# Expert stage of a fused attention and mixture kernel: pairs of 128-row tiles packed at run time, against one 256-row tile per expert in a fixed order

**Trace summary.** How to read it: one execution, slowest core, us unless ns; L and a number is a source line. 1 busy time by engine, 2 the same in 40 slices (tenths; PEclk the granted TensorE clock), 3 DMA queues, 4 the chain that set the end, 5 groups by cost and what they waited for, 6 DMA issues and landing times. The chain is left out here.

```text
span 1226.7 us, 16362 instructions
## 1 busy us (share of the span) xinstructions
PE 931.1 (76%) x5844; PEld 830.3 (68%) x5845; DVE 803.8 (66%) x1332; ACT 364.7 (30%) x603; POOL 246.5 (20%) x188
## 2 busy tenths in 40 slices
PE   0002356898988998798899898989999920989987
PEld 0002246787877887687778787779888810989987
DVE  4987997898699799669979869971100040443543
ACT  4012112413513422351352243132222110432522
POOL 0515103112211311311221041131111116001001
PEclk9999999999999999998999999999999955999999
DMA  8202903003202300410230050001111164365350
GB/s 231 65 32 55 348 32 116 26 27 101 73 22 71 104 26 21 130 51 16 71 105 26 19 156 25 26 20 46 28 42 42 33 220 170 107 220 191 125 187 27
DMA packets 53426, 105.29 MB, mean 86 GB/s; under 512 B 4886, under 2 KB 44584, under 8 KB 53360
## 3 DMA queue, kind: packets, MB, share of 16 engines
q1 hardware_dynamic: 37120, 81.21, 21.1%
q10 hardware_dynamic: 13680, 18.68, 5.6%
q0 software_dynamic: 2560, 4.51, 1.0%
HBM read 83.70 MB, written 24.07 MB: 88 GB/s over the span
## 5 line engine op out<-in xcount | busy, mean ns | idle before, releaser
L807 POOL TENSOR_TENSOR s_gsb<-s_asb,s_bsb 128x384 f32<-128x384 f32 x96 | 105.9, 1103 | 621.4 <-ACT s_bsb L476 621.4
L233 PE MATMUL ps<-s_wo,s_gsb 128*128 128x384 f32 x576 | 203.9, 490 | 4.7 <-issue 4.7
L255 PE MATMUL ps<-s_qk 48*128 48x128 f32 x384 | 47.3, 328 | 173.2 <-DVE s_qk L674 107.0
L255 PEld LDWEIGHTS ps<-s_qk 48*128 48x128 f32 x384 | 35.7, 225 | 177.6 <-issue 108.4
L233 PEld LDWEIGHTS ps<-s_wo,s_gsb 128*128 128x128 f32 x576 | 108.1, 191 | 56.4 <-issue 6.0
L222 PE MATMUL ps<-s_xh,s_wah 128*128 128x384 f32 x288 | 82.8, 399 | 26.3 <-ACT s_bsb L476 15.5
L985 PE MATMUL eps<-e_xtt,e_w1s 128*128 128x128 f32 x768 | 95.0, 286 | 5.8 <-ACT e_xtt L1027 5.8
L985 PEld LDWEIGHTS eps<-e_xtt,e_w1s 128*128 128x128 f32 x768 | 92.8, 202 | 8.0 <-issue 8.0
L1154 DVE TENSOR_TENSOR e_w2l<-e_w2s,e_w2h 128x3072 fp32r<-128x3072 f32 x16 | 53.7, 3358 | 45.7 <-ACT e_w2h L1044 45.7
L474 ACT COPY s_asb<-ps 128x384 f32<-128x384 f32 x96 | 45.9, 478 | 96.8 <-PE ps L222 96.8
L222 PEld LDWEIGHTS ps<-s_xh,s_wah 128*128 128x128 f32 x288 | 51.2, 207 | 34.0 <-ACT s_bsb L476 18.8
(11 more groups left out here) (174 smaller groups left out, 2014.2 us busy)
## 6 DMA issues: line engine op xcount, KB each, us to landing
s_wo<-in_w_out ACTq DMA_DIRECT2D x95, 192.0 KB, 2.4
e_w1s<-in_w SPq DMA_DIRECT2D x8, 1536.0 KB, 6.3
e_w2s<-in_w SPq DMA_DIRECT2D x8, 1536.0 KB, 8.6
expert_rows<-s_gsb SPq DMA_DIRECT2D x1, 11194.0 KB, 37.8
s_gre<-in_are_t SPq DMA_DIRECT2D x8, 672.0 KB, 7.4
s_gim<-in_aim_t SPq DMA_DIRECT2D x8, 672.0 KB, 5.2
s_qk<-in_k_t SPq DMA_DIRECT2D x8, 672.0 KB, 7.5
s_qk<-in_q_t SPq DMA_DIRECT2D x8, 672.0 KB, 5.2
```

The source lines that it names most:

```text
L233: mm = pe.matmul(ps[:, DOWN + t, 0:DM], gsb[:, n % 2, t * P:(t + 1) * P], wo[:, n % WO_BUFS], start=(n == 0), stop=(n == NF1 - 1))
L255: mm = pe.matmul(ps[:, SC + v, pr * CH:(pr + 1) * CH], lanes(kf, pr, j, v), lanes(qf, pr, j, v), start=(c == 0), stop=(c == 1))
L807: pool.tensor_tensor(gsb[:, x % 2], asb[:, x % 2], bsb[:, x % 2], ALU.mult).then_inc(s["g_ready"], 1)
```

**Old kernel.**

| | us |
|---|---|
| runs of the kernel (three) | 1222.37, 1222.39, 1224.63; median 1222.39 |
| span of the profiled execution | 1226.7 |
| PE busy in the span | 931.1 (76%) |
| DVE busy | 803.8 (66%) |
| ACT busy | 364.7 (30%) |
| POOL busy | 246.5 (20%) |
| mean granted TensorE clock | 0.949 |

**Reference program.**

```python
x = gated_linear_attention(q, k, v, a_re, a_im)      # 4 x 8 heads, 768 steps, 48 channels
x = ((x @ w_a) * (x @ w_b)) @ w_out                  # 3072 x 384, inner 1536
do = x @ w_skip > 0                                  # tokens that are computed
e = argmax(x[do] @ w_gate, axis=1)                   # one of 8 experts each
gate = softmax(x[do] @ w_gate)[e]
for each expert e:                                   # w1: 8 x 384 x 1024, w2: 8 x 1024 x 384
    y = gate * (relu(x[mask_e] @ w1[e]) @ w2[e])
out = x;  out[do] += y
```

**Change tried.** The packed tiles become a fixed region of 3072 rows per expert in `expert_rows`, so expert `e`'s rows begin at `3072 * e`. Only the first 256 rows of each region are filled with the empty pattern, in two DMAs. Each expert gets one tile of 256 rows, in the order 0 to 7, written out without loops or registers; rows of an expert beyond 256 are handled afterwards by a loop (`overflow`) over tables. The up product is done in three rounded parts with 256 columns, nine fp32r products for each of 8 blocks, in four banks. w1 and w2 have one staging buffer each, and two buffers each for high and low parts, which ACT and DVE make in quarters, once for each expert, during the tile before. DVE hands over the slots earlier, and makes the tables (now of the overflow) after it has written gate and token number. Core of the diff (the helpers of ACT and DVE, the slot arithmetic and the overflow's bodies are left out):

```diff
-NSLOT = XT_TILES * P
+TILE = 2 * P
+REGION = N
+NSLOT = E * REGION
...
-            src = empty.rearrange("p (o r) -> p o r", o=1).to_broadcast([P, XT_TILES, ROW])
-            sp.dma_start(slots.rearrange("(n p) r -> p n r", p=P), src).then_inc(s["st_init"], 16)
+            src = empty.rearrange("p (o r) -> p o r", o=1).to_broadcast([P, E, ROW])
+            firsts = slots.rearrange("(e m) r -> m e r", e=E)
+            for t in range(TILE // P):
+                sp.dma_start(firsts[t * P:(t + 1) * P], src).then_inc(s["st_init"], 16)
...
+        Y2, XQ = 4, 6
+        BANKS = 4
+        FB = NF2 // BANKS
...
         @block.sync
...
+            load_w1(0)
+            load_w2(0)
+            for x in range(RG):
+                sp.wait_ge(s["st_row"][x], 16 * TPR)
+            load_rows(0, 0)
+            load_rows(1, REGION)
+            sp.wait_ge(s["w1_low"], BANKS)
+            load_w1(1)
+            sp.wait_ge(s["w2_low"], BANKS)
+            load_w2(1)
+            for x in range(E - 2):
+                sp.wait_ge(s["w1_low"], BANKS * (x + 2))
+                load_w1(x + 2)
+                sp.wait_ge(s["w2_low"], BANKS * (x + 2))
+                load_w2(x + 2)
+                sp.wait_ge(s["st_res"][x % 2], 32 * (x // 2 + 1))
+                load_rows(x % 2, (x + 2) * REGION)
...
         @block.tensor
...
+            def up(x, par):
+
+                pe.wait_ge(s["x_low"], 2 * x + 2)
+                if isinstance(x, int) and x == 0:
+                    pe.wait_ge(s["slots_known"], 1)
                 for f in range(NF2):
+                    bank = f // FB
+                    if f % FB == 0:
+                        pe.wait_ge(s["w1_low"], BANKS * x + bank + 1)
+                        if not isinstance(x, int) or x > 0:
+                            pe.wait_ge(s["h_low"], BANKS * (x - 1) + bank + 1)
+                    products = [(w_, x_, c) for w_, x_ in ((w1h, xth), (w1h, xtl), (w1l, xth)) for c in range(KC)]
+                    for i, (w_, x_, c) in enumerate(products):
+                        mm = pe.matmul(ps[:, bank, f % FB * TILE:(f % FB + 1) * TILE],
+                                       w_[:, par, c, f * P:(f + 1) * P], x_[:, par, c],
+                                       start=(i == 0), stop=(i == len(products) - 1))
...
+            def down(x, par):
+
+                for t in range(2):
+                    if not isinstance(x, int) or x > 0:
+                        pe.wait_ge(s["res_ready"], 2 * (x - 1) + t + 1)
+                    for f in range(NF2):
+                        if t == 0 and f % FB == 0:
+                            pe.wait_ge(s["h_low"], BANKS * x + f // FB + 1)
+                            pe.wait_ge(s["w2_low"], BANKS * x + f // FB + 1)
+                        for i, (h_, w_) in enumerate(((hh, w2h), (hh, w2l), (hl, w2h))):
+                            mm = pe.matmul(ps[:, Y2 + t, 0:DM], h_[:, f, t * P:(t + 1) * P], w_[:, par, f],
+                                           start=(f == 0 and i == 0), stop=(f == NF2 - 1 and i == 2))
...
+            turn(0, 0, 0)
+            for x in range(E):
+                up(x, x % 2)
+                if x < E - 1:
+                    turn(x + 1, (x + 1) % 2, (x + 1) // 2)
+                down(x, x % 2)
...
         @block.scalar
...
+            for x in range(E):
+                for i in range(BANKS):
+                    if x < E - 1:
+                        w1_high(x + 1, (x + 1) % 2, i)
+                    relu(x, i)
+                if x < E - 1:
+                    x_high(x + 1, (x + 1) % 2)
+                    for i in range(BANKS):
+                        w2_high(x + 1, (x + 1) % 2, i)
...
         @block.gpsimd
...
+            def send(x, par):
+                for t in range(2):
+                    pool.wait_ge(s["res_ready"], 2 * x + t + 1)
+                    if not isinstance(x, int):
+                        pool.sem_inc(s["sending"], 1)
+                    to_row = rows[:, par, t, DM + 1:DM + 2].bitcast(U32)
```

More of the change, by code:

```diff
@@ L877, in experts, with w1_piece, w2_piece, xt_parts @@
         block = ctx.enter_context(nc.Block())
[L879 to L900, removed]
+        Y2, XQ = 4, 6
+        BANKS = 4
+        FB = NF2 // BANKS
+        def w1_piece(t, i):
+            return t[:, :, i * FB * P:(i + 1) * FB * P]
+        def w2_piece(t, i):
+            return t[:, i * FB:(i + 1) * FB]
+        def xt_parts(t):
+            return ((t[:, 0:2], slice(0, 2), XQ), (t[:, 2:3], slice(0, 1), XQ + 1))
+        def xt_bank(bank, cs):
+            return ps[:, bank].rearrange("p (c t) -> p c t", t=TILE)[:, cs]
+        def overflow(eng, body):
+            eng.wait_ge(s["tables"], 3)
+            used = eng.value_load(over_used[0:1, 0:1], min_val=0, max_val=OV)
+            with eng.If(0 < used):
+                with eng.Fori(0, (OV + 1) // 2) as g:
+                    for par in range(2):
+                        with eng.If(2 * g + par < used):
+                            body(g, par, E + 2 * g + par)
         @block.sync
@@ L908, in _ @@
                 sp.dma_start(all_rows[:, g * TPR:(g + 1) * TPR, 0:DM], src).then_inc(s["ld_row"][g], 16)
[L910 to L945, removed]
@@ L1059, in _, with spilled @@
+            def spilled(g, par, x):
+                for i in range(BANKS):
+                    w1_high(x, par, i)
+                for i in range(BANKS):
+                    w2_high(x, par, i)
+                x_high(x, par)
+                for i in range(BANKS):
+                    relu(x, i)
+            overflow(act, spilled)
         @block.vector
@@ new lines, in h_low, with result @@
+            def h_low(x, bank):
+                dve.wait_ge(s["h_relu"], BANKS * x + bank + 1)
+                low, high = (w2_piece(t, bank).rearrange("p f t -> p (f t)") for t in (hl, hh))
+                dve.scalar_tensor_tensor(low, ps[:, bank], 0.0, high.bitcast(F32), ALU.max, ALU.subtract)\
+                   .then_inc(s["h_low"], 1)
+            def result(x, par, half):
+                for t in range(2):
+                    dve.wait_ge(s["y2_ready"], 2 * x + t + 1)
+                    if t == 0 and (not isinstance(x, int) or x >= 2):
+                        dve.wait_ge(s["st_res"][par], 32 * half)
+                    row = rows[:, par, t]
+                    dve.scalar_tensor_tensor(res[:, par, t], ps[:, Y2 + t, 0:DM], row[:, DM:DM + 1], row[:, 0:DM],
+                                             ALU.mult, ALU.add).then_inc(s["res_ready"], 1)
@@ L1172, in _, with spilled @@
+            def spilled(g, par, x):
+                for i in range(BANKS):
+                    w1_low(x, par, i)
+                for i in range(BANKS):
+                    w2_low(x, par, i)
+                x_low(x, par)
+                for i in range(BANKS):
+                    h_low(x, i)
+                result(x, par, g + E // 2)
+            overflow(dve, spilled)
         @block.gpsimd
```

339 lines of the change are left out of this document (169 added, 170 removed).

**Estimate beforehand.** PE's stream of records was taken as the bound: 36.4 us less there, 2.2 from an earlier start and 0.4 from the tail make 39.0, so 1222.4 - 39.0 = 1183.4, said as 1183.5 us, range 1177 to 1200.

**Outcome.** Change in run time: -2.6%.

| | before | after |
|---|---|---|
| median of the runs, us | 1223.38 (1222.37 to 1224.63, 4 runs) | 1191.85 (1189.92 to 1192.04, 4 runs) |
| span of the profiled execution, us | 1226.7 | 1188.1 |

The ratio is 0.9736 (95% interval 0.972 to 0.9752): 31.5 us faster. The time lies in the forecast range of 1177 to 1200 and 8.4 us above the forecast of 1183.5. The two profiled spans differ by 38.6 us, almost exactly the forecast 39.0. The first experiment explains most of both.

What follows compares the result with a forecast made beforehand.

Steps and rivals of the forecast that it cites:

- PE's stream: Expert stage: PE's records sum to 138.4 us, 141.9 with the cold start, against 178.3 before: 36.4 us less.
- handed over: Before the scatter: DVE has the row numbers ready at 999.5 us instead of 1004.7, 5.2 us earlier.
- DVE holds the scatter: First scatter: DVE's tables and weight parts beside POOL add 1.0 us, with ends 0 and 12.
- the forecast 2.2 us: Start of the expert stage: -5.2 hand-over, +1.0 scatter, +0.5 row load, +1.5 from rows to first up; 2.2 us earlier.
- The rival of a scatter held by DVE: First scatter: each DVE operation blocks POOL for its length, the start slips by up to 12 us, 1194; chance 0.08.
- Late rows: Row loads: results' scatter waits behind a weight load, so rows come late for transposes; 1189, at most 1198; chance 0.20.
- The cold start: PE's first work after the scatter, at about half clock: costs 3.5 us instead of 2.8.
- The step that failed: Expert stage: 178.3 us before, from one profiled execution, and its span's 4.3 us above the median carried over unchanged.
- the remaining 20: Of 178.3 us before, beyond 158.2 of PE records: cold start (2.8), turn-copy-up latencies, row waits, a clock dip.
- The main case: Whole kernel, no rival coming true: 1178 to 1190 us, chance 0.62.
- The scaling: Up product: 256-column fp32r record priced from the 384-column one, 174 x 256/384 = 116 ns.
- The tail: From the last down to the end: 6.1 us instead of 6.5, without a loop's registers; 0.4 less.

Runs made afterwards that it cites:

- The first experiment: The kernel before, unedited, profiled again: median 1223.79 us beside 1223.46, ratio 1.0; the profiled execution took 1222.51.
- run 5: The changed kernel again, no edit: 1189.34 us beside 1223.09 for the kernel before, ratio 0.9713.
- experiment 11: The changed kernel with DVE's low parts of the first expert's w1 made after the scatter landed: 1188.62 us beside 1224.82, one execution.
- experiment 3: The changed kernel with DVE's overflow tables made ahead of gate and token numbers, as before: 1194.73 us beside 1223.46, ratio 0.9774.
- Experiments 2: The changed kernel with the up product in full float32 instead of three rounded parts: 1204.64 us beside 1223.46, ratio 0.9851.
- Experiment 7: The changed kernel with each up product in two halves of 128 columns, 144 records per tile: 1266.32 us beside 1223.09, one execution.
- experiment 10: The kernel before with its DRAM buffer of scattered rows declared as large as after the change: 1224.04 us beside 1224.82, ratio 1.0.
- experiment 8: The changed kernel with 896 rows of each region filled instead of 256, 11.1 MB: 1190.95 us beside 1223.09, ratio 0.9741.
- experiment 4: The changed kernel with 40 dummy products on PE ahead of the first rows: 1189.91 us beside 1223.46.
- experiment 12: The changed kernel with PE dummy products (50 and five), first w1 low parts behind the scatter, w2's behind the rows' low part: 1188.59 us, ratio 0.9716.
- experiment 9: The changed kernel with w1's load for the third to eighth expert held back one tile: 1270.29 us beside 1224.82, one execution.

**Why the prediction was right, and where it was 8 us off.**

**Right by its own steps.** The bound is PE's stream and it closes: 143.6 us from the first up (1037.54) to the end of the last down, where 141.9 were forecast. The row numbers are handed over 5.4 us earlier (5.2 forecast), DVE holds the scatter for 1.3 us (1.0 forecast; 1.6 in run 5), and the first up comes 49.7 us after the stage's start, against 52.0 in experiment 1 and in the first profile alike: the forecast 2.2 us. w1 is issued 8.8 us after an up's start (8.9 forecast), w2 14.4 (15.1), the second half of the results 19.1 (19.0). The rival of a scatter held by DVE was right in kind and small: 1.3 us and not 12, and experiment 11 shows the cause. The Trainium skill, "SBUF — State Buffer" (section "SBUF: two separate sides"), has the port pair that DVE and POOL share as an exclusive lock that is held for the whole of an instruction. In the first profile a step lost at most 0.46 us to DVE's operations of 0.95, and in the worst of all profiles 0.76 (1.73 instead of 0.97, experiment 3). So POOL was never held for all of DVE's work; what held it is not shown. Late rows exist as that rival said, in one tile, for 0.2 us. The cold start cost 2.7 us in up and half a microsecond in the transposes (3.5 forecast). Experiments 2 and 3 take one support away each and lose 13 and about 4 us.

**The step that failed** is the one that set the sum against the one profiled execution: "Of 178.3 us between the first up (1041.84) and the end (1220.17)", and with it "the median of the runs is 4.3 below that span, and I carry the difference over". That took the execution's extra time to lie outside the stage. It lay inside: experiment 1 has 171.5 us for the same stretch. 6.8 us of the forecast gain were the long waits and clock dips of that execution, the very terms named as "the remaining 20". Against experiment 1, the gain from first up to last down is 171.5 - 143.6 = 27.9 us instead of 36.4: 16.7 from up ((10.72 - 8.63) x 8) and 11.2 from waits and latencies. The spans agreed with the forecast because both contained the same long execution, and beyond that by luck: of the 38.6 us, the stage gave 36.5, 2.5 less than forecast, and 2.05 lay ahead of it, for which the prediction has no term.

Luck has a part in the range, too. The main case, without any rival, had 1178 to 1190, and 1191.85 lies just above it. The range reached to 1200 to hold late rows and a held scatter, which cost 0.2 and 1.3 us here; what carried the time up there is the step that failed.

**Terms that were mis-sized.** A record of 256 columns costs 119.9 ns instead of 116: 72 x 8 x 3.9 ns = 2.2 us. The scaling took the whole 174 ns of the 384-column record in proportion to the columns. The two measured widths fit another sum: from 256 to 384 columns a record grows by 54 ns, 0.42 ns for each column, or one column in each cycle of 2.4 GHz; that leaves about 13 ns at both widths which do not shrink with the columns, and 13 + 107 gives the 120. Experiment 7's 111 ns at 128 columns lies above that line (66), so a second bound holds there. That is a fit to three widths and not a tested rule. The rule of the Trainium skill, "TensorE: Matmul & The Clock Gate" (section "Back-to-back issue gap"), N/2.4 + 2.5 ns, which it gives for an isolated product, is 109 at 256 columns. The trace disagrees for these records (120), and agrees with it for one half of a float32 record (108). The tail is 6.9 us (1181.15 to 1188.1) instead of 6.1; experiment 1 has 6.5 and run 5 6.6, so the change gained nothing there.

**What came on top.** In the three profiles with the stage of before (the first, runs 1 and 10) the stage starts at 989.9, 990.7 and 992.1 us; in the eleven built on the change it starts at 986.4 to 991.3, 988.2 in the mean. On average that is 2.7 us earlier, though the two groups touch. Part of it is there at the very beginning: the first constants land 8.8 to 10.3 us after their issue in the eleven, and 11.0 to 11.3 in the three, and the change does not touch that load. The size of the DRAM buffer is not the cause (experiment 10), nor is the amount filled (9.8 us in experiment 8), though the filling may add up to a microsecond later on. What it is stays open. With 29.7 us in the stage (230.0 to 200.3), 2 to 3 ahead of it, and chips and executions that scatter by a few, the 31.5 and 33.7 us of the medians are accounted for.

**What to carry to other kernels.**

A profile is one execution: before a forecast is set against its stretches, compare its time to the median, and if it is longer, suspect the stretches with waits and clock dips, which are also those that a change removes. A matmul's price is not in proportion to its columns: here 384, 256 and 128 columns cost 174, 120 and 111 ns, so take a new width from two measured ones and look for a floor. Loads that share one queue share its order: of the 27.9 us that the stream gained, 16.7 came from up and 11.2 from waits, but a wait put ahead of w1's load cost 80, because the rows stood behind it.

**What the runs showed of the hardware.**

- fp32r records back to back took 111 ns at 128 columns, 120 at 256 and 174 at 384; a float32 record 112 at 128 and 216 at 256. Between 256 and 384 columns fp32r grows by 0.42 ns a column, between 128 and 256 by 0.07.
- A stream of 128-column fp32r records without any idle time ran 31 us at half the clock (experiment 7), and the clock rose with the first 384-column records. In the changed kernel, with 256-column records, it was 0.50 to 1043 us and 1.00 from 1044, the first up having begun at 1037.54.
- In experiment 4 the clock stood at 1.00 while PE idled from 1033.7 to 1036.3 and at 0.50 in the window from 1037, with PE at work again.
- An indirect DMA's step on POOL grew from 0.97 us to between 1.05 and 1.73 beside DVE subtractions of two SBUF operands, in two to four of the 24 steps of each profile; with these subtractions moved behind the scatter (experiment 11) all but the first took 0.97. Steps beside DVE's short table operations kept 0.97, but for one of 1.03 in experiment 12.
- A load of 386 KB from SP took 3.0 us to land with no load issued just ahead of it, and 10.4 right behind two loads of 1536 KB (experiment 9).
